# Attention and gated MLP as one stream of slots: 32-row score matmuls, values over 64 rows, MLP jobs between score tiles

## The diff under test

The 36 tiles per sequence stay, but the queries are cut in 64 x 5 and 64 x 4: one tile now holds 32 queries of each of two blocks, both heads, and the two key halves in neighbouring quadrants of 32 partitions. So a tile is eight score matmuls with 32 output rows each. Maxima and sums are per key half; after the last tile of each stretch (five or four tiles of a pair) four small DMAs exchange them between quadrants, GpSimd and one small exponential merge them, and the reciprocal is scaled by the shift of the half. RX and its DMAs are gone. The values contract over 64 rows. All work stands in one loop of slots on every engine: slot s has score tile s, the steps of older tiles, and at most one MLP job, of half a sequence whose attention is done: one hidden unit (12 matmuls) or half an output channel block (12 matmuls). A stage is 16 jobs in 18 slots, there are 8 stages; the first job stands in slot 34 of 184. The rectified tile goes to SBUF (h), taps and gate read it there, and the sigmoid is made of a tanh.

```diff
-    TILES = 2 * FULL + 1
-    LAG = 5
+    TA, TB = 5, 4
+    SPLIT = PAIRS * TA
+    SLOTS = PAIRS * (TA + TB)
+    STAGES, STEPS = 2 * B, SLOTS // 2          # two lines in the source
+    RING, LAG = 12, 11                         # two lines in the source
+    MERGE, SHIFT, WEIGH, TOTAL = 3, 3, 4, 5
+    VALUES = ((0, 5), (5, KB))
+    EVACUATE = LAG + 1 + len(VALUES)
+    MLP0 = SPLIT - 1 + EVACUATE + 1
+    END = MLP0 + STEPS * STAGES + 6
+    STAGE = [(H_, 0), (H_, 1), (H_, 2), (H_, 3), (H_, 4), None, (H_, 5), (H_, 6), (O_, 0, 0), (H_, 7), (O_, 1, 0),
+             None, (O_, 0, 1), (O_, 1, 1), (O_, 2, 0), (O_, 2, 1), (O_, 3, 0), (O_, 3, 1)]
...
         @block.sync
+            def exchange(k):
+                sp.wait_ge(exps, LAST[k] + 1)
+                for quad in range(4):
+                    sp.dma_start(stats[partner, r, 1, 0:n, :, :],
+                                 stats[own, r, 0, 0:n, :, :]).then_inc(exchanged[k % 2], 16)
...
         @block.tensor
+            def score(s):
+                if s >= 2:
+                    pe.wait_ge(exps, s - 1)
+                for j in range(2):
+                    for q in range(2):
+                        for n in range(2):
+                            rows = slice(n * D, (n + 1) * D)
+                            quad = 32 * (2 * j + q)
+                            last = nc.tensor.matmul(banks[quad:quad + 32, 2 * (s % 2) + n, 0:HALF],
+                                                    R[rows, 2 * p, queries(k, t, j)],
+                                                    R[rows, 2 * p + 1, q * HALF:(q + 1) * HALF],
+                                                    start=True, stop=True)
+            def times_v(k, a, e):
+                for kb in range(a, e):
+                    for j in range(2):
+                        rows = slice(64 * j, 64 * j + 64)
+                        for n in range(2):
+                            c = n * HALF + 32 * kb
+                            last = nc.tensor.matmul(banks[n * D:(n + 1) * D, PV0 + j, 0:32 * n_tiles],
+                                                    V[rows, k % 2, n, kb, :],
+                                                    turned[rows, k % 2, 0:n_tiles, c:c + 32], ...)
+            def output_step(g, d, part):
+                pe.wait_ge(u_split, NF * g + NF // 2 * (part + 1))
...
+            for s in range(END):
+                if s < N_SLOTS:
+                    score(s)
+                (times_v of the stretch that ended 12 and 13 slots ago)
+                (the MLP job of slot s: hidden_unit or output_step)
...
         @block.scalar
+            for s in range(END):
+                (exp_tile(s), in two instructions, one for each head)
+                (exp_shift of the stretch that ended 3 slots ago)
+                (relu, first_tap of the unit of s-1; copy_y; tanh of s-2; u_high of s-3; x_high)
...
         @block.vector
+            for s in range(END):
+                (max_tile(s); taps of the unit of s-2, gate of s-3; sums and reciprocals)
+                (turn(s - LAG); x_low; rotary products and sums)
...
         @block.gpsimd
+            for s in range(END):
+                (merge of the maxima; normalise(s - 10), in two instructions; u_low of the unit of s-3)
+                (times_sin of the rotary embedding)
```

More of the change, by code:

```diff
@@ L103, in rope_attention_conv_gated_mlp @@
[L103 to L110, removed]
+        exchanged = [sem("exchanged_even"), sem("exchanged_odd")]
+        w_hi_done, w_split = sem("w_hi_done"), sem("w_split")
+        cos_done, sin_done, sin_first, rotated = sem("cos_done"), sem("sin_done"), sem("sin_first"), sem("rotated")
@@ L125, in rope_attention_conv_gated_mlp @@
[L125 to L150, removed]
@@ L167, in rope_buffers @@
[L167 to L192, removed]
@@ L194, in rope_attention_conv_gated_mlp @@
[L194 to L211, removed]
+        gate_ready, gated = sem("gate_ready"), sem("gated")
@@ new lines, in rope_attention_conv_gated_mlp, with tile_at, tiles_in @@
+        u_hi_done, u_split = sem("u_hi_done"), sem("u_split")
+        y_step, y_copied = sem("y_step"), sem("y_copied")
+        y_stored = [sem(f"y_stored_{d}") for d in range(ND)]
+        def tile_at(s):
+            b, r = divmod(s, SLOTS)
+            if r < SPLIT:
+                p, t = divmod(r, TA)
+                return b, p, PARTS * b + p, t
+            p, t = divmod(r - SPLIT, TB)
+            return b, p, PARTS * b + PAIRS + p, t
+        def tiles_in(k):
+            return TA if k % PARTS < PAIRS else TB
@@ new lines, in last_slot, with stretch_ending, queries @@
+        def last_slot(k):
+            b, r = divmod(k, PARTS)
+            return SLOTS * b + (TA * (r + 1) if r < PAIRS else SPLIT + TB * (r - PAIRS + 1)) - 1
+        LAST = [last_slot(k) for k in range(STRETCHES)]
+        def stretch_ending(s):
+            return LAST.index(s) if s in LAST else None
+        def queries(k, t, j):
+            if k % PARTS < PAIRS:
+                c = QA // 2 * j + 32 * t
+            else:
+                c = QA + QB // 2 * j + 32 * t
+            return slice(c, c + 32)
@@ new lines, in rope_attention_conv_gated_mlp, with rope_at @@
+        WEIGHTS_AT = [8, 11, 14, 17, 20, 23, 26, 29]
+        COS_AT = [(27, 27), (31, 32), (39, 39), (45, 45)]
+        ADD_AT = [(29, 30), (34, 35), (42, 44), (48, 49)]
+        FIRST_COS_AT = [None, (0, 1), (5, 6), (10, 11)]
+        FIRST_ADD_AT = [None, (2, 3), (7, 8), (12, 13)]
+        def rope_at(table, first, s):
+            out = []
+            for b in range(B):
+                at = first if b == 0 else table
+                r = s - SLOTS * (b - 1) if b > 0 else s
+                for p in range(PAIRS):
+                    for n in range(2):
+                        if at[p] is not None and at[p][n] == r:
+                            out.append((b, 2 * p + n))
+            return out
@@ new lines, in _ @@
+            load_raw(0, 0)
+            sp.dma_start(cos_t[:, :], cos_table).then_inc(cos_in, 16)
+            load_swapped(0, 0)
+            sp.dma_start(sin_t[:, :], sin_table).then_inc(sin_in, 16)
+            load_raw(0, 1)
+            load_swapped(0, 1)
+            for j in range(2, H):
+                if j >= 4:
+                    sp.wait_ge(cos_done, j - 1)
+                load_raw(0, j)
+                sp.wait_ge(rotated, j - 1)
+                load_swapped(0, j)
+                if j == 2:
+                    load_v(0)
+                if j == 3:
+                    load_v(1)
+                    sp.dma_start(taps[:, :, :], conv_w).then_inc(taps_in, 16)
+                if j == 5:
+                    exchange(0)
+                    sp.dma_start(wi_raw[:, :, :], w_in).then_inc(wi_in, 16)
+                if j == 7:
+                    exchange(1)
+                    sp.dma_start(wo_raw[:, :, :], w_out).then_inc(wo_in, 16)
@@ new lines, in _ @@
+            for s in range(END):
+                k = stretch_ending(s)
+                if k is not None and k >= 2:
+                    exchange(k)
+                done = finished_output(s - 2)
+                if done is not None:
+                    store_y(*done)
+                k = stretch_ending(s - EVACUATE)
+                if k is not None and k + 2 < STRETCHES:
+                    load_v(k + 2)
+                for b in range(1, B):
+                    r = s - SLOTS * (b - 1)
+                    for p in range(PAIRS):
+                        if r == SPLIT + TB * (p + 1):
+                            sp.wait_ge(scores, SLOTS * (b - 1) + SPLIT + TB * (p + 1))
+                            for n in range(2):
+                                j = 2 * p + n
+                                if b * H + j >= 2:
+                                    sp.wait_ge(cos_done, b * H + j - 1)
+                                load_raw(b, j)
+                        at = SPLIT + TB if p == 0 else ADD_AT[p - 1][1] + 1
+                        if r == at:
+                            for n in range(2):
+                                j = 2 * p + n
+                                sp.wait_ge(rotated, b * H + j - 1)
+                                load_swapped(b, j)
@@ new lines, in output_step @@
+            def output_step(g, d, part):
+                pe.wait_ge(u_split, NF * g + NF // 2 * (part + 1))
+                if part == 0:
+                    if d == 0:
+                        pe.wait_ge(relu_done, NF * g + 6)
+                    if d == 1:
+                        pe.wait_ge(relu_done, NF * g + 8)
+                    if d >= 2:
+                        pe.wait_ge(y_copied, ND * g + d - 1)
+                out = banks[:, M0 + (OUTPUT_BANK[d] + g) % 2, 0:HALF]
+                dc = slice(d * 128, (d + 1) * 128)
+                for f in range(NF // 2 * part, NF // 2 * (part + 1)):
+                    nc.tensor.matmul(out, wo_hi[:, f, dc], u_hi[:, f, :], start=(f == 0), stop=False)
```

(144 more changed lines are left out.)

741 lines of the change are left out of this document (294 added, 447 removed).

## What the kernel has to compute

```python
q_rot, k_rot = rotate(q), rotate(k)                 # rotary embedding
scores = q_rot @ k_rot.T / sqrt(64)
attn = exp(scores - max(scores)); attn /= sum(attn) + 1e-9
x = (attn @ v), heads side by side                  # (B, 576, 512)
h = max(x @ w_in, 0)                                # (B, 576, 1024)
conv = conv_w[0]*h[t-1] + conv_w[1]*h[t] + conv_w[2]*h[t+1]   # zeros at the ends
y = (h * sigmoid(conv)) @ w_out
```

## The kernel as it stood

| what | us |
|---|---|
| median of 3 runs | 548.58 (544.01 to 552.32) |
| the profiled execution's own span | 544.1 |
| PE busy / weight load | 447.9 (82%) / 344.4 (63%) |
| DVE busy | 379.7 (70%) |
| ACT busy | 259.4 (48%) |
| POOL busy | 207.1 (38%) |
| chain that ended last | PE 63%, DVE 16%, issue 8%, POOL 6%, ACT 4%, DMA 2% |

### Profiler output for the unedited kernel

How to read it: one execution, slowest core, us unless ns; L and a number is a source line. 1 busy time by engine, 2 the same in 40 slices (tenths; PEclk the granted TensorE clock), 3 DMA queues, 4 the chain that set the end, 5 groups by cost and what they waited for, 6 DMA issues and landing times.

```text
span 544.1 us, 16091 instructions
## 1 busy us (share of the span) xinstructions
PE 447.9 (82%) x6784; PEld 344.4 (63%) x6784; DVE 379.7 (70%) x710; ACT 259.4 (48%) x623; POOL 207.1 (38%) x296
## 2 busy tenths in 40 slices
PE   0158866879999888978999789877999799898996
PEld 0023533669996444667997345567997355588996
DVE  3967657669756789648856898858865987936331
ACT  0045545426465555406455554426555653527462
POOL 4535767504223445402323454412323544412221
PEclk9999978898999699789999898899999797998999
DMA  7994112244470122162643120272634110200011
GB/s 276 280 366 170 40 51 89 79 142 138 125 227 36 45 92 84 30 198 73 189 134 129 44 90 10 84 215 72 196 113 150 44 58 35 90 4 1 1 45 43
DMA packets 21656, 58.32 MB, mean 107 GB/s; under 512 B 2640, under 2 KB 6736, under 8 KB 19280
## 3 DMA queue, kind: packets, MB, share of 16 engines
q1 hardware_dynamic: 21584, 57.30, 32.4%
HBM read 43.13 MB, written 4.72 MB: 88 GB/s over the span
## 4 chain that ended last, share of the span: by engine, by line
PE 63%; DVE 16%; issue 8%; POOL 6%; ACT 4%; DMA 2%; SPq 1%; POOLq 0%; ACTq 0%; DVEq 0%
PE banks L330 15%; PE banks L308 13%; PE banks L362 7%; PE banks L363 6%; PE banks L364 6%; DVE turned L585 5%; PE banks L346 5%; PE banks L347 5%; PE banks L348 5%; DVE neg_max L554 4%; DVE x_lo L590 3%; POOL P L693 2%; POOL wi_lo L703 2%; ACT P L440 1%; DVE conv L596 1%
## 5 line engine op out<-in xcount | busy, mean ns | idle before, releaser
L308 PE MATMUL banks<-R 64*128 64x288 f32 (+1 forms) x320 | 126.9, 524 | 53.9 <-ACT P L440 33.0
L440 ACT ACTIVATE P<-banks,neg_max 128x576 f32<-128x576 f32 x144 | 106.5, 740 | 125.8 <-DVE neg_max L554 125.1
L693 POOL TENSOR_SCALAR P<-P,recip 128x576 f32<-128x576 f32 x144 | 105.8, 745 | 125.8 <-DVE recip L571 124.5
L554 DVE TENSOR_REDUCE neg_max<-banks 128x1 f32<-128x576 f32 x144 | 107.5, 747 | 47.9 <-PE banks L308 46.6
L330 PE MATMUL banks<-turned,V 32*64 32x128 f32 (+1 forms) x4608 | 114.1, 317 | 24.4 <-DVE x_lo L590 12.4
L308 PE MATMUL banks<-RX 64*128 64x288 f32 (+1 forms) x320 | 126.9, 525 | 1.1 <-ACT P L440 0.8
L330 PEld LDWEIGHTS banks<-turned,V 32*64 32x64 f32 x4608 | 85.0, 143 | 64.8 <-issue 56.2
L697 POOL TENSOR_TENSOR u_lo<-u,u_hi 128x288 fp32r<-128x288 f32 x64 | 54.0, 845 | 175.9 <-ACT u_hi L473 175.9
L585 DVE STREAM_TRANSPOSE turned<-P 128x576 f32<-128x576 f32 x144 | 109.3, 761 | 1.9 <-POOL P L693 1.5
L308 PEld LDWEIGHTS banks<-R 64*128 64x128 f32 (+1 forms) x320 | 48.4, 203 | 83.6 <-ACT P L440 47.9
L596 DVE SCALAR_TENSOR_TENSOR conv<-banks,taps,conv 128x288 f32<-128x288 f32 x128 | 65.1, 511 | 51.7 <-ACT conv L462 51.6
(11 more groups left out here) (34 smaller groups left out, 488.7 us busy)
## 6 DMA issues: line engine op xcount, KB each, us to landing
V<-v_rows_dram SPq DMA_DIRECT2D x16, 1152.0 KB, 6.5
RX<-R SPq DMA_DIRECT2D x64, 144.0 KB, 4.0
xc<-qk_dram SPq DMA_DIRECT2D x28, 288.0 KB, 2.9
xs<-qk_swapped_dram SPq DMA_DIRECT2D x28, 288.0 KB, 4.0
y_dram<-y_sb SPq DMA_DIRECT2D x8, 576.0 KB, 3.5
wi_raw<-w_in_dram SPq DMA_DIRECT2D x1, 2048.0 KB, 12.4
wo_raw<-w_out_dram SPq DMA_DIRECT2D x1, 2048.0 KB, 17.0
xc_more<-qk_dram SPq DMA_DIRECT2D x4, 288.0 KB, 5.5
```

Source lines behind the costliest of these rows:

```text
L308: last = nc.tensor.matmul(out, x[rows, q, qc], x[rows, k, cols], start=True, stop=True)
L440: nc.scalar.activation(dst, src, ACT.Exp, bias=neg_max[:, c:c + 1], scale=1.0, accum_out=row_sum[:, c:c + 1]).then_inc(exps, 1)
L554: nc.vector.tensor_reduce(out=neg_max[:, c:c + 1], in_=banks[:, 2 * (t % 2):2 * (t % 2) + 2, 0:HALF], axis=AX.XY, op=ALU.max, negate=True) ...
L693: nc.gpsimd.tensor_scalar(p, p, recip[:, c:c + 1], 1.0, ALU.mult, ALU.mult).then_inc(normed, 1)
```

## A guess before measuring

TensorE and VectorE were taken to bound MLP slots about equally, 2.5 us each, 2.9 together. Terms 18, 58, 319, 16, 58 and 12 gave 481 us, 486 with a little for a lower clock; range 455 to 528.

## On the chip

The kernel now needs 4.7% more time.

The changed kernel takes 572.6 us (median of 4 runs, 570.5 to 573.6) against 548.1 us for the kernel before: ratio 1.047, 95% interval 1.040 to 1.055. It is slower; the forecast was 486 us. Executions of one kernel can fall in a slower state, so ratios and intervals here compare the fast runs alone, while medians are of all runs.

A forecast was written before the change was run, and what follows sets the result against it.

The forecast's parts named there:

- before the first score: Start of the kernel: 18 us until the first scores.
- added for a lower clock: Whole kernel: a little added for a lower clock, taking the sum from 481 to 486 us.
- the second half's wait: Each of eight stages: output's second half waits for the last unit's gate, copy and low part, about 2 us, 16.
- a slot of 2.9 us from average loads: 110 slots with MLP: TensorE and VectorE each want 2.5 us, lose some to each other, 2.9 a slot, 319 us.
- the price of the new score and values matmuls: TensorE: a score tile 0.6 us with eight matmuls side by side; values about 4.2 us a pair instead of 8.4.
- the rival in which they do not run side by side: Score tile takes 2 us or more of TensorE, a slot 4, time about 600 us; slower had chance 0.04.
- 34 first slots at 1.7 us each: Slots without MLP before the first job: 34 at 1.7 us, 58 us.
- the end: After the last score: 36 jobs of 1.6 us, 58, and 12 of waits and end.
- the exchange of the maxima: Small merges and DMAs lie off the path, with three slots for each exchange; no time added.
- GpSimd has room: GpSimd, with its 0.85 us for the low part, has room in a slot; no time added.

## Review

### Why the prediction was wrong

The forecast was 486 us (455 to 528), faster with a chance of 0.9; measured were 572.6 us against 548.1 before. By the profiled runs the 87 us between forecast and measurement stand in three places: 46 in slots that take 3.35 us instead of 2.9 even without the long wait, 29 in the first 34 slots, and 20 in the wait itself, forecast at 16 and worth 36. Some 10 go the other way, 5 before the first score and 5 that the forecast had added for a lower clock.

**The main cause of the slower time** is a wait built into the order of the MLP jobs. In each stage of 18 slots the first second half of an output block (slot 12) needs the last hidden unit (slot 9). Between them lie, in order, rectifier, three taps, tanh, gate, high part and low part, on three engines, each behind that engine's attention work of the same slot. TensorE stood idle 6.07 us in the stage shown in the trace, up to 7.1, and then ran at a granted clock of 0.50 for six us, 34 matmuls in 5.9 us against 77 in the next 4.9. With the second halves reading units that were ready long before, all matmuls kept, the kernel took 537.4 us, 35 less and 0.979 of the kernel before. With all work kept and only the job list reordered, the last unit one slot earlier and an empty slot before each of the two blocks that wait for it, it took 542.9 (0.990, interval 0.981 to 0.998).

**The forecast saw this wait and mis-sized it.** It gave the second half's wait about 2 us in each of eight stages, 16 in all; TensorE waited 47.3 us in the trace, ten waits of up to 7.1, and taking the wait away gave 35. The forecast counted the last unit's gate, copy and low part (0.44, 0.44 and 0.79 us in the trace) behind each other; it left out the taps and the tanh ahead of them, that each operation stands in a queue behind a maximum, a transpose, an exponential or rotary products, that the block in slot 10 waits in the same way for the last unit's bank (15.4 us in the trace), and that the clock falls to 1.2 GHz behind such a gap.

**Wrong: a slot of 2.9 us from average loads.** The forecast put TensorE and VectorE at 2.5 us a slot each and added 0.4. With the wait taken away the 109 slots between the 35th score tile and the last still took 365 us, 3.35 each; in all versions without the long wait they took 3.2 to 3.4. The work is not spread evenly: hidden units stand in 8 of 18 slots and values in 2 of every 4 or 5. A slot with an output block and no values took 2.4 us, close to TensorE's 0.71 for the scores and 1.6 for twelve matmuls; a slot with values mostly 3.5 to 4.1. In the reordered kernel VectorE was busy 93% and TensorE 88% of eight slots with hidden units. The average of the fuller engine's load slot by slot is more than the larger of two averages. Leaving one tap out of that kernel gave 20.5 us for 64 taps, half of a tap's 0.6 us each, while TensorE's wait for the low parts fell by only 2 us; so VectorE's load is on the path in these slots, with TensorE's close behind.

**Right: the price of the new score and values matmuls.** Eight 64 x 32 matmuls, sixteen instructions, took 0.71 us at full clock, 0.6 forecast; so the rival in which they do not run side by side, at 600 us, is excluded as the cause. Values took 1.59 + 1.32 us for a stretch of five tiles and 1.32 + 1.10 for four, 5.3 us for a pair; 4.2 was forecast.

**Wrong: 34 first slots at 1.7 us each.** They took 87 us, not 58. The forecast took the rate of a steady stretch, though the kernel before itself needed 77 us from its first maximum (28.9) to its first MLP matmul (105.8), for 36 tiles. In the first 100 us half of the score instructions took 682 ns or more, against a median of 427 over the whole run, and a first values portion 2.9 us instead of 1.6. That is about the rate of 1.2 GHz, at which a tile's scores took 1.2 us behind the gap above, though the granted clock of the first slots is recorded as 0.90 on average. Splitting the weights three slots later took 3 us off these slots, moving the weights' low parts to VectorE 3, in one profiled run each; what sets the rest was not settled.

**Wrong by a count: the end.** The forecast put 36 jobs behind the last score; 31 are left there, the last score's own slot included. The two parts of this term cancelled by luck: without the long wait the end took 71 us against 70 forecast, but for 31 jobs at 2.3 us each instead of 36 at 1.6 and 12 of waits.

**Put at nothing: the exchange of the maxima.** The forecast had small merges and DMAs off the path, with three slots for each exchange. ScalarE waited 18.7 us for the merged maxima in the changed kernel and 25.7 in the reordered one, and there one of these waits, 1.45 us, stood straight before the rectifier that TensorE waited 1.47 us for. What the exchange costs in all was not measured.

**Right, but its work was not priced: GpSimd has room.** Its busy time rose from 207 to 343 us: 83 more of scaling, as two of 288 columns take 664 ns each where one of 576 took 745, 31 of sine products that VectorE did before, and 25 of merges. That was not what bound: with one instruction for both heads the kernel took 564.3 us, 8 less for 55 us less of GpSimd, and in the fastest version, described below, 530.3 against 530.9. But taps, at 500 to 520 ns each before with one operand in PSUM, took up to 1.4 us from SBUF: in the stage shown two took 2.15 us, starting beside a sine product of GpSimd. The Trainium skill, "SBUF — State Buffer", section "Who interferes with whom", says that a VectorE instruction with two SBUF inputs contends with a GpSimd instruction that reads SBUF, and that the port pair they share is an exclusive lock; the rows agree, as the two taps ended 1.07 us, the time of two alone, after the product. All 128 taps together grew by 21 us of VectorE (86.4 against 65.1); what that cost in time no run separates.

**What stays open.** How the 3.3 us a slot divide between VectorE's load, TensorE's bunched values and waits one slot apart was not settled. Moving rotary work, three portions of values, a chain placed earlier and an earlier transpose lost 3 to 15 us each. Leaving the sine products out of the reordered kernel gave 10 us, half of it in the first slots by the profile. No run took the exchange away. A third bank for the MLP, so that hidden units and output blocks could alternate, was not tried.

The new layout of the work is not slower by itself: with the reordered jobs, values one slot later, rotary products moved and the weights split later with their low parts on VectorE, all the work took 530.9 us, 0.974 of the kernel before. Of the 62 us forecast as gain, 14 are there.

### What to carry to other kernels

When two stages are folded into one stream of slots, put each slot's jobs in a table with the load of every engine in that slot, and sum the largest entry of each row; averages over the stream hide the peaks. For every job ask in which slot, and behind what in its queue, the last thing it waits for is done: one slot of distance is not one slot of slack. And look at the clock behind a long idle gap on TensorE: the gap of 6 us here was followed by 5.9 us of matmuls at half rate.

### What the runs showed of the hardware

- Matmuls of 64 rows by 32 outputs in all eight places of the array ran side by side: sixteen instructions of 288 columns in 0.71 us, each of them 427 ns long.
- GpSimd's scaling with two scalars per row took at least 813 ns for 576 columns and 571 for 288 (medians 822 and 582): halving the columns shortens it by 30%. With one scalar per row 576 columns took 745. The means in the stream were higher, 923 and 664.
- In the first 45 us sixteen score instructions took 1.2 us, as they did at 213.7 us, where the granted clock is 0.50, while here it is recorded as 1.00. Which is right was not settled.
- A gap of 6 us was followed by 5.9 us at 1.2 GHz (granted clock 0.50). With the longest wait for a low part at 3.0 us instead of 7.1, the mean granted clock of the profiled run was 0.959 instead of 0.922.
